# Two key banks, narrow key-value products, halved logarithms moved, and key copies moved to ScalarE

### Which function is being tuned?

```python
def _attn_ref(q, k, v, a_re, a_im):          # q, k, v, a_*: [4, 8, 768, 48]
    mag = np.sqrt(a_re * a_re + a_im * a_im)
    scale = np.minimum(mag, 0.999) / (mag + 1e-06)
    a_re_n, a_im_n = (a_re * scale, a_im * scale)
    ...
    for t in range(S):
        new_re = ar * S_re - ai * S_im
        new_im = ar * S_im + ai * S_re
        kv = np.einsum('bhd,bhe->bhde', k[:, :, t], v[:, :, t])
        S_re, S_im = (new_re + kv, new_im)
        y[:, :, t] = np.einsum('bhd,bhde->bhe', q[:, :, t], S_re)

def reference(...):
    ...                                       # attention rows become x, [3072, 384]
    x = _moe_ref(x=x, **moe_kwargs)           # h = x @ w_in; g = h * cos(h); g @ w_out
    return _moe2_ref(x=x, **moe2_kwargs)      # each row through one of 8 experts
```

### What does the change do?

- The two halves of the turned keys go to banks 1 and 7 (`KEYS`), and TensorE turns both halves first, then the first half of the queries; the second half of the queries comes after the output of the tile before. The output has bank 6 alone.
- The key-value product of a head, until now one matmul with 96 columns of weights, is three with 32 columns each, each in its own column tile of TensorE.
- The logarithms are kept whole: the operation of VectorE that halved and capped them (128x1152) is gone, the cap moves into the operation after it, the factor of a half into the scale of the exponentials, and the factor 2e-6 into a bias (`ln_tiny`, a constant).
- At two of the three positions in a group both copies of the turned keys are on ScalarE; at the position `at_tile == 1` VectorE still makes the first one.

```diff
@@ -428,6 +428,7 @@
         emit(NS - 1, 0, (NS - 1) // 2)
 
     QUARTER = 32
+    KEYS = (1, 7)
 
     def quarter_turns():
 
@@ -730,7 +732,7 @@
         def magnitude_inverse(j):
             act.wait_ge(mag_log, j + 1)
             nc.scalar.activation(flat(sq_im[:, :, :]), flat(logd[:, j % LOGS, :, :]), ACT.Exp,
-                                 scale=-0.5).then_inc(inv_mag, 1)
+                                 scale=-0.5, bias=ln_tiny[:, 0:1]).then_inc(inv_mag, 1)
 
         def arctan(j):
             act.wait_ge(ratio, j + 1)
@@ -767,8 +769,8 @@
             wait(act, qchain, n - 1)
             wait(act, kchain, n - 1)
             wait(act, row_out, 16 * (n - 1))
-            nc.scalar.activation(eq[:, n % 2, :], bank[0][:, 0:M], ACT.Exp)
-            nc.scalar.activation(ek[:, n % 2, :], bank[0][:, 0:M], ACT.Exp, scale=-1.0).then_inc(exps, 1)
+            nc.scalar.activation(eq[:, n % 2, :], bank[0][:, 0:M], ACT.Exp, scale=0.5)
+            nc.scalar.activation(ek[:, n % 2, :], bank[0][:, 0:M], ACT.Exp, scale=-0.5).then_inc(exps, 1)
 
         def copy_q(n, hf):
             act.wait_ge(qT_ps, 2 * n + hf + 1)
@@ -780,12 +782,12 @@
             act.wait_ge(kT_ps, 2 * n + hf + 1)
             wait(act, scores, 2 * n - 1 + hf)
             nc.scalar.copy(kT[:, hf * HH:(hf + 1) * HH, :],
-                           bank[1][0:2 * D, :].rearrange("p (h t) -> p h t", h=HH)).then_inc(kT_copied[hf], 1)
+                           bank[KEYS[hf]][0:2 * D, :].rearrange("p (h t) -> p h t", h=HH)).then_inc(kT_copied[hf], 1)
 
         def copy_x(n):
             act.wait_ge(y_done, n + 1)
             nc.scalar.copy(x_raw[:, n, :, :].rearrange("p k t -> p (k t)"),
-                           bank[6 + n % 2][:, 0:M]).then_inc(x_copied, 1)
+                           bank[6][:, 0:M]).then_inc(x_copied, 1)
 
         def rows_of_group(x, g):
 
@@ -844,8 +846,11 @@
             j, at_tile = divmod(n, G)
             if n + 1 < NT:
                 decays(n + 1)
+            turning = at_tile == 1 and j + 1 < NG
+            if not turning:
+                copy_k(n, 0)
+            copy_k(n, 1)
             copy_q(n, 0)
-            turning = at_tile == 1 and j + 1 < NG
             logging = at_tile == 2 and j + 3 < NG
             inverting = at_tile == 0 and j + 2 < NG
             folding = at_tile == 0 and j + 1 < NG
@@ -859,7 +864,6 @@
                 square_re(j + 3)
             if inverting:
                 magnitude_log(j + 2)
-            copy_k(n, 1)
             copy_q(n, 1)
             if turning:
                 cosines(G * (j + 1), G, folds + 2)
@@ -1159,17 +1163,12 @@
             x = flat(ai[:, j % 3, :, :])
             nc.vector.tensor_tensor(x, x, flat(ar[:, j % 2, :, :]), ALU.mult).then_inc(ratio, 1)
 
-        def half_log(j):
+        def whole_log(j):
             dve.wait_ge(mag_log, j + 1)
             dve.wait_ge(inv_mag, j + 1)
             m = flat(logd[:, j % LOGS, :, :])
-            nc.vector.tensor_scalar(m, m, 0.5, LOG_CAP, ALU.mult, ALU.min).then_inc(log_half, 1)
-
-        def whole_log(j):
-            dve.wait_ge(log_half, j + 1)
-            m = flat(logd[:, j % LOGS, :, :])
-            nc.vector.scalar_tensor_tensor(out=m, in0=flat(sq_im[:, :, :]), scalar=-1e-6, in1=m,
-                                           op0=ALU.mult, op1=ALU.add).then_inc(log_ready, 1)
+            nc.vector.scalar_tensor_tensor(out=m, in0=m, scalar=2.0 * LOG_CAP, in1=flat(sq_im[:, :, :]),
+                                           op0=ALU.min, op1=ALU.subtract).then_inc(log_ready, 1)
 
         def wrap(n, src):
             dve.wait_ge(rounded, n + 1)
@@ -1257,7 +1256,6 @@
         invert(0)
         magnitude(0)
         take_ratio(0)
-        half_log(0)
         whole_log(0)
         range_re(1)
         guess_times(1)
@@ -1269,7 +1267,6 @@
         wrap(2, bank[3][:, 0:M])
         k_side(0)
         q_side(0)
-        half_log(1)
         whole_log(1)
         for n in range(G, AHEAD):
             wrap(n, bank[1 + n][:, 0:M])
@@ -1303,7 +1301,6 @@
             if summing:
                 guess_times(j + 3)
             if inverting:
-                half_log(j + 2)
                 whole_log(j + 2)
             if n == NT - 3:
                 low_x(0)
@@ -1492,15 +1489,18 @@
                 pe.wait_ge(wrapped, min(n + AHEAD - 1, NT))
             mm(bank[0][:, 0:M], upto[:, :], tile(logd, n), start=True, stop=True).then_inc(front, 1)
 
-        def turn(n, hf):
+        def turn_keys(n, hf):
 
             pe.wait_ge(k_ready, n + 1)
-            wait(pe, kT_copied[1 - hf], n + hf)
+            wait(pe, kT_copied[hf], n)
             for h in range(HH):
-                last = nc.tensor.transpose(bank[1][0:2 * D, h * P:(h + 1) * P],
+                last = nc.tensor.transpose(bank[KEYS[hf]][0:2 * D, h * P:(h + 1) * P],
                                            kf[:, n % 2, hf * HH + h, :, :].rearrange("p s d -> p (s d)"),
                                            ident[:, :])
             last.then_inc(kT_ps, 1)
+
+        def turn_queries(n, hf):
+
             pe.wait_ge(q_ready, n + 1)
             wait(pe, qT_copied, 2 * n + hf)
             for h in range(HH):
@@ -1514,9 +1514,12 @@
             pe.wait_ge(v_in[n % RING], ring_need(n, 16))
             wait(pe, state_ready, outers_to(n))
             for h in range(H):
-                last = mm(bank[5][0:2 * D, h * D:(h + 1) * D],
-                          kf[:, n % 2, h, :, :].rearrange("p s d -> p (s d)"),
-                          vs[:, n % RING, h, 0:D], start=True, stop=True)
+                for third in range(2 * D // QUARTER):
+                    rows = slice(third * QUARTER, (third + 1) * QUARTER)
+                    last = mm(bank[5][rows, h * D:(h + 1) * D],
+                              kf[:, n % 2, h, :, :].rearrange("p s d -> p (s d)")[:, rows],
+                              vs[:, n % RING, h, 0:D], start=True, stop=True,
+                              tile_position=(0, third * QUARTER))
             last.then_inc(u_done, 1)
 
         def score(n, hf):
@@ -1533,7 +1536,7 @@
             c = n % C
             pe.wait_ge(v_in[n % RING], ring_need(n, 16))
             pe.wait_ge(masked, 2 * n + 2)
-            wait(pe, x_copied, n - 1)
+            wait(pe, x_copied, n)
             if c > 0:
                 pe.wait_ge(state_ready, outers_to(n))
             values = vs[:, n % RING, :, :].rearrange("p h w -> p (h w)")
@@ -1556,12 +1559,14 @@
         front_sums(1)
         pe.wait_ge(wrapped, AHEAD)
         for n in range(NT):
-            turn(n, 0)
+            turn_keys(n, 0)
+            turn_keys(n, 1)
+            turn_queries(n, 0)
             if n % C < C - 1:
                 outer(n)
-            turn(n, 1)
             if n > 0:
                 output(n - 1)
+            turn_queries(n, 1)
             if n + AHEAD < NT:
                 pe.wait_ge(exps, n + 2)
                 phase(n + AHEAD, bank[0][:, 0:M])
```

More of the change, by code:

```diff
@@ L86, in build @@
     halfpi = place("halfpi", [P, 1])
+    ln_tiny = place("ln_tiny", [P, 1])
     slot_tok = place("slot_tok", [P, 2, NS])
@@ L283, in build @@
     mag_log = sem("mag_log")
-    log_half = sem("log_half")
     log_ready = sem("log_ready")
@@ L633, in _ @@
         nc.gpsimd.memset(halfpi[:, :], math.pi / 2).then_inc(consts, 1)
+        nc.gpsimd.memset(ln_tiny[:, :], math.log(2e-6)).then_inc(consts, 1)
         nc.gpsimd.memset(upto[:, :], 1.0).then_inc(consts, 1)
@@ L637, in _ @@
         nc.gpsimd.memset(state[:, :, :, D:WIDE], 0.0).then_inc(pads, 1)
-        pool.wait_ge(consts, 4)
+        pool.wait_ge(consts, 5)
         nc.gpsimd.affine_select(out=ident[:, :], in_=ident[:, :], compare_op=ALU.not_equal, fill=1.0,
@@ L814, in _ @@
         act.preload_act_table_set("natural_log_exp_and_others")
-        act.wait_ge(consts, 7)
+        act.wait_ge(consts, 8)
         reciprocal_guess(0)
@@ L1129, in _ @@
     def _(dve):
-        dve.wait_ge(consts, 7)
+        dve.wait_ge(consts, 8)
         nc.vector.tensor_scalar(upto_turns[:, :], upto[:, :], 1.0 / TURN, None, ALU.mult).then_inc(consts_v, 1)
@@ L1283, in step @@
             inverting = at_tile == 0 and j + 2 < NG
-            copy_k(n, 0)
+            if at_tile == 1 and j + 1 < NG:
+                copy_k(n, 0)
             if sizing:
@@ L1472, in _ @@
         mm = nc.tensor.matmul
-        pe.wait_ge(consts, 7)
+        pe.wait_ge(consts, 8)
         pe.wait_ge(consts_v, 1)
@@ L1544, in output @@
                         continue
-                    dst = bank[6 + n % 2][quarter * QUARTER:(quarter + 1) * QUARTER, kk * P:(kk + 1) * P]
+                    dst = bank[6][quarter * QUARTER:(quarter + 1) * QUARTER, kk * P:(kk + 1) * P]
                     weights, moving = (states, qT[:, n % 2, h, :]) if of_state else (values, aT[:, h, :])
```

### What does the profiler show before the change?

How to read it: one execution, slowest core, us unless ns; L and a number is a source line. 1 busy time by engine, 2 the same in 40 slices (tenths; PEclk the granted TensorE clock), 3 DMA queues, 4 the chain that set the end, 5 groups by cost and what they waited for, 6 DMA issues and landing times.

```text
span 1075.3 us, 21420 instructions
## 1 busy us (share of the span) xinstructions
PE 966.3 (90%) x6847; PEld 892.4 (83%) x6848; DVE 567.5 (53%) x977; ACT 564.2 (52%) x1037; POOL 257.2 (24%) x272
## 2 busy tenths in 40 slices
PE   0579999899699999999999999984599999999996
PEld 0267777788599999999999999984489998899985
DVE  4489999977485646564646464528122222222221
ACT  5567878765486757576767666640122222222221
POOL 0000000000045544443535353420122122221211
PEclk9889999999899999999999999985799999999999
DMA  9326666336247647373737373737777767871110
GB/s 179 55 49 110 112 107 110 66 67 164 103 149 235 231 144 245 128 250 123 256 117 256 117 256 123 242 130 228 247 249 242 257 200 253 252 242 32 38 38 2
DMA packets 209977, 172.18 MB, mean 160 GB/s; under 512 B 152583, under 2 KB 157762, under 8 KB 209536
## 3 DMA queue, kind: packets, MB, share of 16 engines
q1 hardware_dynamic: 202832, 160.01, 51.9%
q0 software_dynamic: 3968, 10.82, 3.1%
q10 hardware_dynamic: 3120, 0.59, 0.4%
HBM read 111.58 MB, written 61.18 MB: 161 GB/s over the span
## 4 chain that ended last, share of the span: by engine, by line
PE 77%; DVE 7%; DMA 6%; issue 5%; ACT 4%; DVEq 0%; ACTq 0%; SPq 0%; POOL 0%; POOLq 0%
PE bank L1581 19%; PE bank L1592 19%; PE bank L1721 12%; PE bank L1691 12%; DMA wexp<-expert_parts 4%; PE bank L1699 2%; PE bank L1547 2%; PE bank L1527 2%; PE bank L1611 1%; PE bank L1484 1%; PE bank L1500 1%; PE bank L1667 1%; PE bank L1485 1%; PE bank L1507 1%; PE bank L1517 1%
## 5 line engine op out<-in xcount | busy, mean ns | idle before, releaser
L1407 DVE SCALAR_TENSOR_TENSOR rr<-bank,rr 128x384 f32<-128x384 f32 x128 | 71.4, 557 | 136.2 <-ACT rr L924 136.1
L1581 PE MATMUL bank<-x_hi,win_lo 128*128 (+1 forms) x384 | 134.0, 349 | 4.8 <-DVE range L1393 4.8
L659 POOL TENSOR_TENSOR ew_lo<-ew_raw,ew_hi 128x512 fp32r<-128x512 f32 x96 | 128.6, 1340 | 14.9 <-issue 7.0
L1592 PE MATMUL bank<-wout_hi,g_lo 128*128 128x384 f32 x384 | 129.1, 336 | 2.3 <-DVE g_lo L1412 2.3
L991 ACT CAST hT_hi<-bank 128x512 fp32r<-128x512 f32 x62 | 33.3, 590 | 185.2 <-PE bank L1699 185.2
L1581 PE MATMUL bank<-x_hi,win_hi 128*128 (+1 forms) x384 | 130.3, 339 | 0.0
L1581 PE MATMUL bank<-x_lo,win_hi 128*128 (+1 forms) x384 | 130.0, 338 | 0.0
L1592 PE MATMUL bank<-wout_hi,g_hi 128*128 128x384 f32 x384 | 128.8, 335 | 0.0
L1592 PE MATMUL bank<-wout_lo,g_hi 128*128 128x384 f32 x384 | 128.4, 334 | 0.0
L1721 PE MATMUL bank<-wexp,hT_hi 128*128 x496 | 127.0, 337 | 0.0
L657 POOL CAST ew_hi<-ew_raw 128x512 fp32r<-128x512 f32 x96 | 62.0, 646 | 264.5 <-DMA ew_raw<-in_moe_w 264.5
(11 more groups left out here) (193 smaller groups left out, 1980.8 us busy)
## 6 DMA issues: line engine op xcount, KB each, us to landing
wexp<-expert_parts SPq DMA_DIRECT2D x96, 512.0 KB, 4.7
ew_raw<-in_moe_w SPq DMA_DIRECT2D x96, 256.0 KB, 3.0
expert_parts<-ew_hi SPq DMA_DIRECT2D x96, 256.0 KB, 2.1
expert_parts<-ew_lo SPq DMA_DIRECT2D x96, 256.0 KB, 2.5
ar<-in_a_re SPq DMA_DIRECT2D x24, 192.0 KB, 4.6
qs<-in_q SPq DMA_DIRECT2D x24, 192.0 KB, 2.9
ks<-in_k SPq DMA_DIRECT2D x24, 192.0 KB, 3.5
vs<-in_v SPq DMA_DIRECT2D x24, 192.0 KB, 2.9
```

Of the source, the lines that this page charges most:

```text
L659: nc.gpsimd.tensor_tensor(ew_lo[:, i % PB, :], ew_raw[:, i % PB, :], ew_hi.bitcast(F32)[:, i % PB, :], ALU.subtract).then_inc(piece_split, 1)
L1407: nc.vector.scalar_tensor_tensor(out=r, in0=bank[f % HB][:, 0:GT], scalar=TURN, in1=r, op0=ALU.mult, op1=ALU.mult).then_inc(g_full, 1)
L1581: last = mm(bank[f % HB][:, 0:GT], w[:, kk, f * P:(f + 1) * P], x[:, bass.ds(g * G, G), kk, :], start=(m == 0), stop=(m == len(parts) - 1))
L1592: last = mm(bank[4 + t][:, 0:M], a[:, f % 2, t * P:(t + 1) * P], w[f // FQ][:, f % FQ, :], start=(f == 0 and m == 0), stop=(f == FC - 1 an ...
```

### How long did it take before?

| what | value |
|---|---|
| median of 3 runs | 1077.37 us (1073.33 to 1077.44) |
| profiled execution, its own time | 1077.06 us |
| its span | 1075.3 us |
| PE busy | 966.3 us, 90% of the span |
| DVE busy | 567.5 us, 53% |
| ACT busy | 564.2 us, 52% |
| PE on the chain that ended last | 77% of the span |

### What happened to the run time?

Faster: a run takes 1.5% less time than it did.

The changed kernel takes 1060.47 us (median of 4 runs, 1059.47 to 1062.16) against 1077.40 us before: the ratio is 0.985, with a 95% interval of 0.9824 to 0.9876, so it is faster by 16.9 us. The profiled execution has a span of 1057.4 us against 1075.3, 17.9 us less.

What follows compares the result with a forecast made beforehand. The prediction took VectorE's list as the attention loop's tightest, with TensorE right behind. It summed 10 us in the loop, about 3 in the last tiles and 1 at the start to 14 us: 1063.5 us, range 1054 to 1072.

Steps and rivals of the forecast that it cites:

- The time and the sign: Whole kernel: 1063.5 us, 8 chances in 10 for 1054 to 1072; faster by over 0.5% at 0.80.
- VectorE is the tightest list and TensorE is right behind: Attention loop: in a 28.70 us period of three tiles VectorE is busy 26.32 us, TensorE 26.22, ScalarE 22.59.
- The loop's term: Attention loop: 1.95 us off VectorE per period, not all on the path; 1.3 us for each of about 7.5 periods, 10 us.
- ScalarE would stay under 24 us of work in a period: Attention loop: ScalarE gets two copies, about 1.2 us, and stays under 24 of 28.70 us.
- The end's term: Last tiles of the attention: about 3 us saved, where TensorE alone is the limit.
- The start's term: Start of the kernel: 1 us saved.
- The later stages: Feed-forward stages after the attention's first 285 us or so: should move earlier as they are.
- The product's size: TensorE's key-value product: 48 narrow matmuls in 0.8 to 1.0 us against 1.48, some 0.5 us saved for each of 20 tiles.
- The two banks: Key transposes in the attention: the second key bank takes away the second transposes' wait for VectorE's copy; no separate size given.

Runs made afterwards that it cites:

- VectorE's part alone: Kernel before with whole logarithms and ScalarE's first key copies, the last tile's among them; wide product, one key bank and old orders stay: 1063.58 us against 1077.95.
- last copy alone: Kernel before with only the last tile's first key copy moved from VectorE to ScalarE, one key bank kept: 1073.88 us against 1077.18, ratio 0.9966.

### Why the prediction came out right in sum, and where its steps missed

**The main cause.** Most of the 16.9 us comes from VectorE's shorter list, and the largest single piece of that is one place: the key copy of the last tile, which stood behind VectorE's split of the feed-forward weights. The halving dropped and the key copies moved to ScalarE, with the wide product and one key bank kept, gave 14.4 us. In that kernel TensorE's wait for the last tile's first key copy fell from 3.93 to 1.06 us and the step from tile 21's output copy to tile 22's from 12.27 to 6.91 us. The other two parts are small alone: the narrow product 1.8 us, the two key banks 1.2 us, hardly clear of nothing. In the profiled execution of the full change 12.7 of the 17.9 us were gained in the attention; the other 5.2 us were gained in the later stages, in which no instruction was changed, and their cause is not shown. With VectorE's part alone 10.8 of 13.9 us were gained in the attention.

**The time and the sign** were right: 1063.5 us forecast, in a range of 1054 to 1072, and 1060.5 us measured. That the sum came so close is luck in good part: of the 14 us it was made of, the loop's 10 were some 8 too many, and the last tiles' 3 and the later stages' nothing were 11 too few together.

**"VectorE is the tightest list and TensorE is right behind"** was right for the kernel before: the part that touches VectorE's and ScalarE's lists alone gave 14.4 us, shortening TensorE's product alone 1.8, and in the loop they gained 3.1 and 0.8 us. The Trainium skill says in "TensorEngine Tiling (Array Packing)", section "PSUM Bottleneck", that after a faster TensorE the copies out of PSUM can become the limit, and to use both ScalarE and VectorE for them. This case agrees with the first half: with the narrow product alone TensorE waited 11.4 us in five periods for VectorE's key copy, for 6.4 before. As to the second, both engines made key copies in every tile before; with both copies of two tiles in three on ScalarE the kernel was 2.6 us faster than with them split, in intervals that overlap.

**The loop's term was too large.** The prediction counted 1.3 us for each of 7.5 periods, 10 us. The traces show 1.8 us in all between the key products of tiles 2 and 19 (17 tiles) with the full change, and 3.1 with VectorE's part alone. In periods at the full clock it was 0.9 us a period with the full change and 0.8 with VectorE's part alone, and two stretches at the lower clock, some 1.2 us each, took a part of it back from the full change. The prediction had seen the mechanism, that the copy of a period's third tile only filled a wait for ScalarE's exponential, but not its size. That wait grew from 0.20 to 1.40 us. In five periods VectorE's list lost 9.9 us with VectorE's part alone, of which 6.0 came back as its waits, nearly all for ScalarE, and 3.9 were gained: the loop is a ring of the engines, and VectorE's list is one part of it. With VectorE's part and the narrow product together, one key bank kept, ScalarE ran without a wait from the exponential at 150.88 us to that at 160.46, for which VectorE then waited 1.39 us; ahead of 150.88 ScalarE had itself waited 3.20 us for TensorE's log sum, and that 1.02 us for VectorE. The ring's time can't be read from the busy shares; the wait for ScalarE's exponential, as short as 0.20 us, was the sign that ScalarE's list was at this place as late as VectorE's. That ScalarE would stay under 24 us of work in a period nearly held: 24.09 of 28.81 us from tile 9 to 12, for 23.31 before.

**The end's term was too small, and for another reason than given.** The prediction gave 3 us for the last tiles, "where TensorE alone is the limit". The account from tile 19 to the first feed-forward matmul is 8.9 us, 6.3 of them in one step. TensorE was not the limit there: it stood still for 3.93 us behind VectorE, and then ran part of its work at half the clock. In the window from 268.9 to 278.9 us the mean granted clock was 0.66 before the change, where full is 2.4 GHz and the lower level 1.2; in the same work after the change it was 1.00. The output of tile 22 took 3.57 us in the chain that ended last, for 1.90 of tile 21. Moving that one copy to ScalarE alone gave 3.3 us. The second key bank is another cure for the same place: with two banks and that copy back on VectorE nothing was lost (1059.4 us).

**The start's term**, 1 us for the halvings ahead of the loop, measured 2.0 us up to the key product of tile 2, in which also one key copy lies.

**The later stages** were to "move earlier as they are". They moved by 12.7 us and took 5.2 us less besides, a term of the sum that was put at nothing. The lower clock level in the routing lasted 3.4 us less, but that is not it: with the full change and one key bank it lasted as long as before, and these stages took 782.6 us all the same. All seven kernels of this study with a larger part of the change took 781.7 to 785.2 us for these stages, the four others 786.9 to 789.4 us. No cause was shown.

**The product's size** was forecast as 0.8 to 1.0 us for 48 narrow matmuls. They pass in 0.81 us in the chain (0.88 in the timeline row), where the 16 wide ones passed in 1.32 us (253.64 to 254.96), a factor of 1.6. The Trainium skill's page "TensorE: Matmul & The Clock Gate", section "Why this matters for your kernels", has 2.38 for three column tiles of 32 output columns each with 512 moving columns. No run here shows that figure: the 1.6 is with 48 moving columns, and it sets the narrow matmuls against wide ones, each of which did the work of three. What it is worth depends on the rest: 1.8 us alone, 1.9 us more on top of VectorE's part with one bank (16.3 against 14.4), but 5.0 us with two banks, where the second queries are turned behind it. In two periods at the full clock it is nothing with one bank (55.72 and 55.71 us) and 1.8 us with two (57.40 and 55.56).

**The two banks** were taken for a plain relief, "takes away the wait of the second transposes". They do that, and they also put the second half of the queries behind the product and the output. ScalarE then waited 18.3 us in five periods for it with the banks alone, and the loop got 2.7 us longer, which ate nearly half of what the last step gained, 12.27 to 6.38 us. In the full change they are worth 0.6 us, which is within what the runs scatter.

### What carries over to other kernels?

Look at the seams before counting periods: an engine's long operation for the next stage (here two weight splits of 1.7 us each) in front of a 0.7 us copy that another engine waits for cost 3.3 us, while the same copies in all other rounds of the loop cost about 2.6 us, and the clock was at its lower level after the wait. Where a wait of 0.2 us for another engine already stands in the fullest list, take that engine as equally late there, and expect more than half of what is taken off the first to come back as a longer wait (6.0 of 9.9 us here). Compare periods from one operation to the same operation, not in windows of equal times. When parts of a change cure the same place, test each part alone as well as taken away: here taking away either cure showed nothing.

### What did the runs show of the hardware that was not expected?

TensorE's clock. After the attention comes the routing, in which TensorE has little to do; the granted clock is at its lower level there, for 47.8 us before the change and 44.4 us after it. The window of the kernel before:

```profile
719.10:766.90 47.80, 22.07 (x85) 19.08 (x86) 23.34 (x94) 3.71 (x9) 2.96 (x6) 0.50 0.68 216
```

and of the changed kernel:

```profile
706.30:750.70 44.40, 20.88 (x81) 18.26 (x81) 23.33 (x94) 3.34 (x8) 2.96 (x6) 0.50 0.69 211
```

The work of the stage is the same, and other kernels of this study had either length, the full change with one bank 47.8 us too; so the length does not go with the change. In the changed kernel's loop there are also two stretches of 3.4 us at the lower level that the kernel before does not have, one of them this:

```profile
85.10:88.50 3.40, 3.40 (x13) 2.56 (x13) 3.37 (x4) 1.75 (x4) 0.00 (x0) 0.51 1.23 159
```

The other is near 198 us. Such a stretch cost about 1.2 us of a period: 29.96 and 30.01 us with one, 28.81 without. That is why the full change gained less in the loop (1.8 us) than VectorE's part alone (3.1), though its periods at the full clock were no longer. They came in the four kernels of this study that have the narrow product, two key banks and all or a part of what takes work off VectorE, one to three of them, and in none of the seven others. What brings them on no run isolates.

The later stages. The time from the first feed-forward matmul to the end was 786.9 to 789.4 us in four kernels (before, narrow product alone, two banks alone, last copy alone) and 781.7 to 785.2 us in the seven others. No instruction of these stages was changed. The first feed-forward stage shows it in the tile view of its rounding operation (count, lengths, first and last start), in the changed kernel:

```profile
L920 ACT ACTIVATE kr<-bank x128: 480/492/495, 278.7 to 693.7; 128x384 f32<-128x384 f32 x128
```

and with the narrow product alone:

```profile
L916 ACT ACTIVATE kr<-bank x128: 478/492/496, 288.0 to 706.9; 128x384 f32<-128x384 f32 x128
```

That is 415.0 against 418.9 us between the first and the last. In the last stage the median of the 186 matmuls of the rows' low part with the expert weights was 397 ns in each of the four and 389 or 390 ns in each of the seven. What the first four share is that they lack the new constant, and with it the addresses of nearly all tiles and the instruction lists of two engines differ; even with the halving back, which keeps the constant, the time was 784.4 us. Which of these makes the 3 us or so stays open.
